# Gate logits with the gate as weight and the tokens moving, in four column tiles

### Which function is being tuned?

```python
def reference(r, k, v, w, u, moe_w_in, moe_w_out, moe2_w_gate, moe2_w1, moe2_w2):
    # linear attention with decay; batch 4, heads 8, 768 tokens, head width 48
    for t in range(S):
        y[:, :, t] = einsum('bhd,bhde->bhe', rt, state + einsum('bhd,bhe->bhde', u * kt, vt))
        state = w * state + einsum('bhd,bhe->bhde', kt, vt)
    x = y as [3072 tokens, 384]
    # dense layer, d_ff 2048
    x = square(relu(x @ w_in)) @ w_out
    # routing over 8 experts: token and expert pairs by falling logit, at most 384 tokens an expert
    logits = x @ w_gate                      # [3072, 8]
    ...                                      # assigned[token] = expert
    out[mask_e] = relu(x[mask_e] @ w1[e]) @ w2[e]   # d_ff 1024
```

### What was edited?

The gate is padded from 8 to 32 columns. For each slice k, the gate (128x32) is the weight and the 128 tokens of tile b move; the output goes to partitions 32b to 32b+31, so that the four tiles of a block lie under each other in one 128x128 area. All four tiles' products are made in the X2 task of tile 0. ScalarE copies that area to `LT`, TensorE transposes it in the task of tile 1, and ScalarE copies the 8 true columns of each of the four groups into `Lm`. The last block does the same, with VectorE making both copies; its third slice of `x2T` is now copied by ScalarE in one piece, and no longer by VectorE in two halves.

```diff
+EP = 32
-        wg = sb("wg", [128, KT, NE])
+        wg = sb("wg", [128, KT, EP])
+        LT = sb("LT", [128, BATCH * EP])
-        LOGITS = U[0][:, 0:BATCH * NE]
+        LAST_T, LAST = U[0][:, 0:BATCH * EP], U[0][:, BATCH * EP:2 * BATCH * EP]
...
 # ScalarE, task X2
                     copy(x2row, bank[:, 0:DM]).then_inc(row_done, 1)
-                    copy(Lm[:, bass.ds(n + BATCH, 1), :].rearrange("p a e -> p (a e)"),
-                         bank[:, DM:DM + NE]).then_inc(lg_done, 1)
+                    if b == 0:
+                        copy(LT[:, :], bank[:, DM:DM + BATCH * EP]).then_inc(lt_done, 1)
+                    if b == 1:
+                        copy(Lm[:, BATCH * (c - 1):BATCH * c, :], bank[:, DM:DM + BATCH * EP].rearrange(
+                            "p (b e) -> p b e", e=EP)[:, :, 0:NE]).then_inc(lg_done, 1)
...
 # ScalarE, last block
             copy(x2T[:, 0, :], ACC[0][:, :]).then_inc(acc_act, 1)
+            act.wait_ge(acc_mm, 3)
+            copy(x2T[:, 2, :], ACC[2][:, :]).then_inc(acc_act, 1)
...
 # VectorE, last block
             nc.vector.tensor_copy(x2T[:, 1, :], ACC[1][:, :]).then_inc(acc_dve, 1)
-            dve.wait_ge(acc_mm, 3)
-            for half in range(2):
-                at = slice(half * BLK // 2, (half + 1) * BLK // 2)
-                nc.vector.tensor_copy(x2T[:, 2, at], ACC[2][:, at]).then_inc(acc_dve, 1)
             dve.wait_ge(tab, TAB_STEPS + 1)
             dve.wait_ge(logit_mm, 1)
-            step(ts(Lm[:, 0:LATE, :], LOGITS.rearrange("p (b e) -> p b e", e=NE), 0.0, None, ALU.add))
+            nc.vector.tensor_copy(LT[:, :], LAST_T).then_inc(lt_done, 1)
+            dve.wait_ge(logit_tr, 1)
+            step(ts(Lm[:, 0:LATE, :], LAST.rearrange("p (b e) -> p b e", e=EP)[:, :, 0:NE], 0.0, None, ALU.add))
...
 # TensorE
+            def logits(k, bank):
+                for b in range(BATCH):
+                    ins = mm(bank[EP * b:EP * (b + 1), :], wg[:, k, :], x2T[:, k, b * 128:(b + 1) * 128],
+                             start=(k == 0), stop=(k == KT - 1), skip_group_check=True)
+                return ins
...
 # task X2
-                    for k in range(KT):
-                        ins = mm(bank[:, DM:DM + NE], x2T[:, k, b * 128:(b + 1) * 128], wg[:, k, :],
-                                 start=(k == 0), stop=(k == KT - 1))
+                    if b == 0:
+                        for k in range(KT):
+                            ins = logits(k, bank[:, DM:DM + BATCH * EP])
+                    if b == 1:
+                        pe.wait_ge(lt_done, c - 1)
+                        ins = nc.tensor.transpose(bank[:, DM:DM + BATCH * EP], LT[:, :], ident[:, :])
...
 # last block
-            logits(0, *range(BATCH))
+            logits(0, LAST_T)
             pe.wait_ge(acc_dve, NC)
-            logits(1, *range(BATCH))
-            pe.wait_ge(acc_dve, NC + 1)
-            logits(2, 0, 1)
-            pe.wait_ge(acc_dve, NC + 2)
-            logits(2, 2, 3).then_inc(logit_mm, 1)
+            logits(1, LAST_T)
+            pe.wait_ge(acc_act, NC + 1)
+            logits(2, LAST_T).then_inc(logit_mm, 1)
...
+            pe.wait_ge(lt_done, NC)
+            nc.tensor.transpose(LAST, LT[:, :], ident[:, :]).then_inc(logit_tr, 1)
             count(0, 0, range(LATE, NT), 0)
             transpose_x2(0)
...
-        "u": u.reshape(-1), "w_gate": moe2_w_gate,
+        "u": u.reshape(-1), "w_gate": np.pad(moe2_w_gate, ((0, 0), (0, EP - NE))),
```

More of the change, by code:

```diff
@@ L258, in bass_attention_moe_routed_moe @@
         lg_done = sem("lg_done")
+        lt_done = sem("lt_done")
+        logit_tr = sem("logit_tr")
         acc_mm = sem("acc_mm")
@@ L907, in body @@
                         nc.vector.tensor_copy(upperb, upper[:, :]).then_inc(tab, 1)
-                        dve.wait_ge(lg_done, EARLY)
+                        dve.wait_ge(lg_done, NC - 1)
                         step(ts(Lm[:, LATE:NT, :], Lm[:, LATE:NT, :], 0.0, None, ALU.add))
@@ L1216, in evacuated @@
                 if kind == "X2":
-                    pe.wait_ge(lg_done, u - 2 * BATCH + 1)
+                    pe.wait_ge(row_done, u - 2 * BATCH + 1)
+                    if b == 0:
+                        pe.wait_ge(lt_done, c - 1)
+                    if b == 1:
+                        pe.wait_ge(lg_done, c - 1)
             def scores(u, r_t, k_t, banks):
@@ L1293, in task @@
                     if post and not att:
-                        pe.wait_ge(lg_done, BATCH * (c - 2))
+                        pe.wait_ge(row_done, BATCH * (c - 2))
+                        pe.wait_ge(lg_done, c - 2)
                 u = BATCH * c + b
@@ L1323, in task @@
                     for k in range(KT):
-                        nc.tensor.transpose(bank[:, k * 128:(k + 1) * 128],
-                                            x2T[:, k, b * 128:(b + 1) * 128], ident[:, :])
-                    for k in range(KT):
-                        ins = mm(bank[:, DM:DM + NE], x2T[:, k, b * 128:(b + 1) * 128], wg[:, k, :],
-                                 start=(k == 0), stop=(k == KT - 1))
+                        ins = nc.tensor.transpose(bank[:, k * 128:(k + 1) * 128],
+                                                  x2T[:, k, b * 128:(b + 1) * 128], ident[:, :])
+                    if b == 0:
+                        for k in range(KT):
+                            ins = logits(k, bank[:, DM:DM + BATCH * EP])
+                    if b == 1:
+                        pe.wait_ge(lt_done, c - 1)
+                        ins = nc.tensor.transpose(bank[:, DM:DM + BATCH * EP], LT[:, :], ident[:, :])
                     ins.then_inc(x2_mm, 1)
@@ L1383, in _ @@
                         ins.then_inc(acc_mm, 1)
[L1385 to L1389, removed]
             def transpose_x2(b):
```

### Where does the old version spend its time?

How to read it: one execution, slowest core, us unless ns; L and a number is a source line. 1 busy time by engine, 2 the same in 40 slices (tenths; PEclk the granted TensorE clock), 3 DMA queues, 4 the chain that set the end, 5 groups by cost and what they waited for, 6 DMA issues and landing times.

```text
span 870.8 us, 15642 instructions
## 1 busy us (share of the span) xinstructions
PE 838.8 (96%) x6129; PEld 726.0 (83%) x6129; DVE 507.2 (58%) x1136; ACT 264.9 (30%) x490; POOL 222.3 (26%) x193
## 2 busy tenths in 40 slices
PE   7999999999999999999999999979999999999795
PEld 6988888888888888888888888868888889989795
DVE  5577646666666665666665444556667657756220
ACT  1243324333333333334333444301122122122221
POOL 4533333333333333332321300001112111122111
PEclk7599999999999999999999999979999999999898
DMA  8445125566565556556564455417457466565830
GB/s 250 135 153 157 47 76 177 192 202 199 167 216 182 193 179 202 189 193 216 178 203 154 165 178 198 158 38 258 161 197 251 176 216 219 199 225 176 334 131 27
DMA packets 62905, 156.05 MB, mean 179 GB/s; under 512 B 8304, under 2 KB 11760, under 8 KB 62832
## 3 DMA queue, kind: packets, MB, share of 16 engines
q1 hardware_dynamic: 56304, 140.90, 47.7%
q0 software_dynamic: 3072, 9.44, 3.3%
q10 hardware_dynamic: 3456, 4.72, 1.5%
HBM read 103.65 MB, written 51.38 MB: 178 GB/s over the span
## 4 chain that ended last, share of the span: by engine, by line
PE 83%; DMA 8%; DVE 3%; issue 2%; SPq 2%; POOL 1%; ACT 1%; POOLq 0%; ACTq 0%; DVEq 0%
PE ACC L1352 24%; PE U L1339 23%; PE U L1480 8%; PE ACC L1493 8%; DMA stage<-in_ew 5%; PE P L1311 4%; PE P L1224 3%; PE P L1308 2%; PE P L1412 2%; DMA rk<-x_rows,rowidx 2%; PE P L1255 2%; PE P L1327 1%; PE P L1233 1%; SPq L548 1%; PE P L1240 1%
## 5 line engine op out<-in xcount | busy, mean ns | idle before, releaser
L886 DVE TENSOR_TENSOR hr<-hr 128x512 f32<-128x512 f32 x96 | 71.5, 744 | 115.1 <-ACT hr L683 114.7
L683 ACT ACTIVATE hr<-U 128x512 f32<-128x512 f32 x96 | 57.3, 597 | 224.8 <-PE U L1339 224.8
L1352 PE MATMUL ACC<-HH,WH 128*128 128x512 f32 x282 | 117.7, 417 | 0.0
L1339 PE MATMUL U<-XH,WH 128*128 128x512 f32 x288 | 114.4, 397 | 0.0
L1339 PE MATMUL U<-XL,WH 128*128 128x512 f32 x288 | 114.2, 397 | 0.0
L1339 PE MATMUL U<-XH,WL 128*128 128x512 f32 x288 | 114.1, 396 | 0.0
L1352 PE MATMUL ACC<-HH,WL 128*128 128x512 f32 x282 | 111.6, 396 | 0.0
L1352 PE MATMUL ACC<-HL,WH 128*128 128x512 f32 x282 | 111.5, 395 | 0.0
L589 POOL TENSOR_TENSOR tok<-tok,sdiag 128x384 f32<-128x384 f32 x24 | 29.9, 1247 | 242.7 <-DVE sdiag L867 242.7
L896 DVE TENSOR_TENSOR HL<-hr,HH 128x512 fp32r<-128x512 f32 x96 | 75.0, 781 | 21.8 <-ACT HH L667 21.6
L667 ACT ACTIVATE HH<-hr 128x512 fp32r<-128x512 f32 x96 | 60.7, 632 | 84.9 <-DVE hr L886 84.9
(11 more groups left out here) (199 smaller groups left out, 1560.4 us busy)
## 6 DMA issues: line engine op xcount, KB each, us to landing
stage<-in_ew SPq DMA_DIRECT2D x80, 256.0 KB, 3.1
split_high<-stage SPq DMA_DIRECT2D x80, 256.0 KB, 2.0
split_low<-stage SPq DMA_DIRECT2D x80, 256.0 KB, 2.0
WH<-split_high SPq DMA_DIRECT2D x40, 512.0 KB, 5.6
WL<-split_low SPq DMA_DIRECT2D x40, 512.0 KB, 6.2
tok<-in_tok SPq DMA_DIRECT2D x24, 576.0 KB, 6.0
rk<-in_rk SPq DMA_DIRECT2D x22, 448.0 KB, 5.2
stage<-in_dw SPq DMA_DIRECT2D x8, 768.0 KB, 4.3
```

The lines of the kernel that those rows point to most:

```text
L683: nc.scalar.activation(hr[:, s % 2, :], U[s % 2][:, :], ACT.Relu).then_inc(relu_done, 1)
L886: tt(hr[:, s % 2, :], hr[:, s % 2, :], hr[:, s % 2, :], ALU.mult).then_inc(sq_done, 1)
L1339: ins = mm(U[s % 2][:, :], w_up((WH, WL)[a], k, s), (XH, XL)[b][:, q, k, :], start=(n == 0), stop=(n == 3 * KT - 1))
L1352: ins = mm(ACC[j][:, :], w_down((WH, WL)[a], s, j), (HH, HL)[b][:, s % HRING, :], start=(s == 0 and a == b), stop=(s == NF1 - 1 and a == 1))
```

### What were the times without the change?

| | |
|---|---|
| device time, median of 3 | 868.86 us |
| the profiled execution, its time and its span | 872.64 us, 870.8 us |
| TensorE matmul busy | 838.8 us (96%) |
| TensorE weight load busy | 726.0 us (83%) |
| VectorE busy | 507.2 us (58%) |
| ScalarE busy | 264.9 us (30%) |
| GpSimd busy | 222.3 us (26%) |
| granted TensorE clock, mean | 0.965 |
| logit products in X2 tasks (L1327) | 120 instructions, 14.7 us busy |
| logit products of the last block (L1387) | 24 instructions, 2.7 us busy |
| chain that ended last | TensorE 83%, DMA 8%, VectorE 3% |

### Did it help?

New time over old: 0.9904, so faster.

The kernel takes 861.35 us (median of 4 runs, 859.19 to 861.39) instead of 869.0 us (4 runs, 868.59 to 869.69): ratio 0.9904, 95% interval 0.9891 to 0.9916, so 7.65 us less. The forecast of 864.7 us had the direction, and a little more than half of the gain. In what follows a "product" in a count is one instruction on TensorE; a float32 product is two of them, so the 12 float32 products of a block are 24.

A forecast was written before the change was run, and what follows sets the result against it. TensorE's queue was taken to bound the kernel in the dense-layer stage. 0.7 us saved a block, 3.5 us in five, plus 0.3 us in the last block, about 4 us in sum, gave 864.7 us, range 861.3 to 866.8.

The forecast's parts named there:

- What bounds the kernel: Dense-layer stage: TensorE goes from matmul to matmul without pause, so time taken from its queue comes off the end.
- What was taken away: 20 X2 tasks: six logit instructions each hold the queue 0.59 us, 2.36 us for a block of four tiles, five blocks.
- What was added: Per block: 24 instructions in 13 slots, 1.5 us, plus a transpose and shape change; 1.65 us instead of 2.36.
- the other case: Narrow logit products of a block: all four really overlap, 0.8 us; up to 7 us saved in five blocks.
- The order in the queue: TensorE's narrow products: queue in order, only one product's second half overlapping the next one's first; four tiles cost as two.
- The small terms: Each block's X2 tasks: a transpose adds 0.11 us, changing the tile shape perhaps 0.05 us.
- The last block: Last block's logits, on the path: faster products and earlier third-slice copy, against a copy, transpose and two handovers; 0.3 us gained.
- The way to a slower kernel: X2 tasks: column tiles don't overlap, 3.3 us a block plus 0.1 for the transpose, kernel 874 us; chance of slower 0.06.

### Why was the prediction right in direction and short by nearly half of the gain?

**What bounds the kernel: right.** The prediction said that TensorE's queue sets the end in the stage with the dense layer, and that whatever is taken from its queue there comes off the time. The main products of that stage have 0.0 us of idle time before them in both traces. In each of five blocks of tasks the queue was held 1.40 us less by the timeline, 7.0 us together; the last block's logits began 7.13 us earlier, counted from the first changed task; and the kernel became 7.65 us faster (869.0 us before, 861.35 after).

**What was taken away: right.** The six logit instructions of each 128-token tile, which held the queue for 0.59 us, 2.36 us a block of four, are gone.

**What was added: this step failed.** The prediction took the 24 new instructions of a block (12 float32 products of two instructions each) for 13 slots of 0.115 us in a queue in order, 1.5 us, with no difference between two and four parts of the array. They take 0.79 us: four start together, and the fours end 0.10 to 0.12 us apart. Two runs show that it is the number of column tiles, parts of the array that write 32 output partitions each: 24 more such instructions all in one tile cost 2.61 us a task (0.109 us each, one at a time; the kernel 873.97 us), the same 24 in two tiles 1.30 us (in pairs; 867.27 us). The slot length was nearly right, 0.115 against 0.109 us; the number that run in a slot was wrong: four, not two with half of each overlapped. This one step is why a block gained 1.40 us and not 0.7. It came from one row: 16 score products in 1.09 us, called nine slots, though nine times 0.115 is 1.04 and 1.09 is nine and a half. Eight pairs 0.11 us apart, with 0.1 us more at either end, fit better, and single moments of that stretch, in the trace of before, tell the two apart: two products run after the start, four at the next wave. The full overlap was named in the prediction as the other case, 0.8 us and up to 7 us in five blocks, and that is the case that came.

**The main cause of the gain** is the packing into four column tiles, not the turning. With tokens as weight, an instruction cost 0.098 us (0.59 us for six) to move 8 columns. Turned, it moves 128 columns and costs 0.109 us in its tile, and there are as many, 24 a block: in one tile they would be 2.61 us, by what the 24 added ones cost there, against 2.36, no gain. Only because four run at once does the block's price fall to 0.79 us. The Trainium skill says the same of the mechanism ("TensorE: Matmul & The Clock Gate", Part 3: Packing small matmuls — row/col tiling): products whose outputs lie in different groups of 32 partitions run at once, with 2.38 times the speed for three tiles of 512 columns. The traces here agree: 2.61 us to 1.30 for two tiles, and to 0.79, the gap behind them included, for four: 3.3 times.

**The order in the queue: half right.** With all three slices of one column tile first and then the next tile, the 24 products take 1.52 us instead of 0.79 (863.44 us for the kernel). A queue strictly in order would have needed 2.3 us by my count, and it is not strict: with 24 added instructions in one tile, three of the real ones, for other tiles, started 0.11 us ahead of the last added one, which stands before them in the program. The order costs something, but the one that the change uses, four tiles of one slice in turn, keeps all four tiles at work.

**The small terms: one met, one too low.** The new transpose costs 0.11 us as forecast. The change of the tile shape was put at 0.05 us; no row had it, and ahead of the narrow products there are 0.09 us more. Another 0.09 us stand behind them, inside the 0.79, where the queue goes back to full width: 0.18 us a block in all, so the term was too low by 0.13 us. The Trainium skill ("TensorEngine Tiling (Array Packing)", Key Properties) says that a change of the tiling mode drains the engine. That fits these gaps; no run here isolates it.

**The last block: underestimated.** Forecast 0.3 us, an estimate without a sum, measured 0.79 us from the start of the logits to their first use (2.85 to 2.06 us), or 0.70 us from the last down product ahead of them. The 24 products shrank from 2.74 to 1.21 us, of which 0.41 us are a wait for VectorE's copy of the second slice of features. That the full overlap made the difference here too is likely, but the third slice is now copied earlier too, by ScalarE, and no run parts the two. With this part alone put back, that stretch is 2.85 us again, and the kernel takes 861.75 us; the 0.4 us between that and 861.35 us are not resolved by the runs.

**The way to a slower kernel** was that column tiles do not overlap: 0.136 us an instruction, 3.3 us a block, 874 us for the kernel. The tiles do overlap, so it did not come. The price without overlap was 0.109 us an instruction, 2.61 us a block, in the kernel with 24 more of them in one tile. That this kernel took 873.97 us is chance: it pays them on top of the whole change.

### What carries over to other kernels?

When a product has few weight or output columns and TensorE's queue is the bound, count its cost as waves: the time of one product in its tile, divided by the number of column tiles that work side by side, and some 0.09 us where the queue enters the narrow shape and again where it leaves it. Turning the operands pays only with the packing, so check that the neighbours in the queue go to different tiles, and expect a copy and a transpose behind it, which here were 0.11 us in the queue. Before a row with several instructions in it is turned into a price per instruction, look at single moments in it: how many run at once tells more than the mean.

### What did the runs show of the hardware beyond that?

A product on 128x32 of the array costs 0.109 us for 128 moved float32 columns in each of its two instructions, whether one, two or four tiles work. The load of a narrow weight does not explain it: the state products of attention, with a weight of 48 columns and 48 columns moved, go two at a time, 16 of them in 0.49 us (181.80 to 182.29 us in the kernel after), so a pair with its weights takes 0.06 us at most.

```profile
181.80 0.56 PE L1244 MATMUL P<-tok,KW 128*48 128x48 f32 x16
182.29 0.50 PE L1373 MATMUL ACC<-HH,WH 128*128 128x512 f32 x1
```

With six products of one tile in a row in the queue, the next tile's still began before they were through: 24 products took 1.52 us, neither the 2.3 us of a strict order nor the 0.79 us of a free one. Products for a free tile passed one that waited for a busy tile. That three can wait at a tile before the queue is held up fits the starts in these kernels, but no run was made to test it.
